# A fused attention, routing and MLP kernel: the first tile's operands built in place, v loaded in longer rows, and six matmuls ahead of the first scores

## The diff under test

The first tile's seven operands (n = 0) are written by GpSimd straight into the ring's slots. They are still stored to the scratch array for later units, from there, but the first tile's loads are gone, and TensorE waits on GpSimd's builds. The arrays that shared those slots move: q_raw, k_raw and bias into `y`'s memory, spread and den_turned behind probs. Stores of tile 0 have a semaphore of their own, and the second tile's loads wait for it. v is laid out on the host so that a block needs two loads in place of four, with 2048-byte rows in the large one. Six matmuls of `ones` with `ones` into mix_bank come ahead of attention's first scores.

```diff
+        first_out = sem("first_out")
         def operand(n, q):
-            g = PRODUCTS * n + q
+            if n == 0:
+                return first_out, 16 * PRODUCTS
+            g = PRODUCTS * (n - 1) + q
             return op_out[g % 2], 16 * (g // 2 + 1)
+        def home(n, q):
+            return ring[:, BUILD[q], :, :, :] if n == 0 else staged[:, (PRODUCTS * (n - 1) + q) % 2, :, :, :]
...
-        PIECES = {10: ((0, 0), (0, 1)), 11: ((0, 2),), 12: ((0, 3),), 13: ((0, 4), (0, 5)), 14: ((0, 6), (1, 0), (1, 1)),
-                  15: ((1, 2),)}
+        PIECES = {11: ((0, 0), (0, 1)), 12: ((0, 2), (0, 3)), 13: ((0, 4), (0, 5)), 14: ((1, 0), (1, 1)),
+                  15: ((0, 6), (1, 2))}
...
             def store_operand(n, q):
...
+                landed = first_out if n == 0 else op_out[(PRODUCTS * (n - 1) + q) % 2]
                 sp.dma_start(scratch[n // PAIR_TILES][n % PAIR_TILES, BUILD[q], :, :],
-                             staged[:, g % 2, :, :, :].rearrange("p s c n -> p (s c n)").bitcast(F32)).then_inc(op_out[g % 2], 16)
+                             home(n, q).rearrange("p s c n -> p (s c n)").bitcast(F32)).then_inc(landed, 16)
             def load_slot(p, t, i, mlp=0, built=None):
...
+                if isinstance(p, int) and p == 1:
+                    sp.wait_ge(first_out, 16 * PRODUCTS)
...
-                for h in range(2):
-                    sp.dma_start(vv[:, buf, 0:QT_N - 1, h, :],
-                                 v[m, 0:whole, h * D:(h + 1) * D].rearrange("(t p) d -> p t d", p=PART)).then_inc(v_in[buf], 16)
-                    sp.dma_start(vv[0:S % PART, buf, QT_N - 1, h, :],
-                                 v[m, whole:S, h * D:(h + 1) * D]).then_inc(v_in[buf], 16)
+                sp.dma_start(vv[:, buf, 0:QT_N - 1, :, :].rearrange("p t h d -> p (t h d)"), v[m, :, :]).then_inc(v_in[buf], 16)
+                sp.dma_start(vv[0:S % PART, buf, QT_N - 1, :, :].rearrange("p h d -> p (h d)"),
+                             v_rest[m, :, :]).then_inc(v_in[buf], 16)
...
             load_w1(1)
-            sp.wait_ge(bias_ok, 1)
-            sp.wait_ge(scored, 3 * BLOCKS)
-            for i in (P1, P2, P6, P3, P5):
-                load_slot(0, 0, i, built=0)
-            for q in range(3, 5):
-                store_operand(1, q)
-            sp.wait_ge(biased, ALL)
-            load_slot(0, 0, P7, built=0)
-            load_slot(0, 0, P4, built=0)
-            for q in range(5, PRODUCTS):
+            for q in range(3, PRODUCTS):
                 store_operand(1, q)
...
             def make_operand(n, q):
...
-                if g >= 2:
-                    pool.wait_ge(op_out[g % 2], 16 * (g // 2))
-                nc.gpsimd.tensor_copy(staged[:, g % 2, 0, :, :], src).then_inc(op_hi, 1)
+                to = home(n, q)
+                if n == 0 and i == P1:
+                    pool.wait_ge(bias_ok, 1)
+                if n and g >= PRODUCTS + 2:
+                    sent, count = operand(n, q - 2) if q >= 2 else operand(n - 1, q + PRODUCTS - 2)
+                    pool.wait_ge(sent, count)
+                nc.gpsimd.tensor_copy(to[:, 0, :, :], src).then_inc(op_hi, 1)
...
+            pe.wait_ge(ones_ok, 1)
+            for n in range(6):
+                nc.tensor.matmul(mixes[:, 0:PART], ones[:, :], ones[:, :], start=True, stop=True)
             for n in range(-4, ALL):
                 stage(n)
...
                     pe.wait_ge(w1_ok, PRODUCTS * u + i + 1)
-                    pe.wait_ge(ring_in[i], 16 * (p + 1))
+                    if isinstance(p, int) and p == 0:
+                        pe.wait_ge(op_ok, BUILD.index(i) + 1)
+                    else:
+                        pe.wait_ge(ring_in[i], 16 * p)
```

More of the change, by code:

```diff
@@ L98, in pt_slots, with build @@
     return out
-def build(nc, qT, kT, v, wg, wA, wB, out):
+def build(nc, qT, kT, v, v_rest, wg, wA, wB, out):
     ctx = ExitStack()
@@ L156, in build @@
         outside = share("outside", [PART, 2 * PART], F32)
[L157 to L161, removed]
         last_at = y_at + 4 * (ROWS - PAIR_ROWS) * DM
@@ L164, in build @@
         vv = share("vv", [PART, 2, QT_N, 2, D], F32)
-        spread = share("spread", [LANES + 2 * QT_N, QT_N, 2, D], F32R)
-        den_turned = share("den_turned", [LANES + 2 * QT_N, PART], F32R)
+        q_raw = share("q_raw", [PART, 2, S], F32)
+        k_raw = share("k_raw", [PART, 2, S], F32)
+        bias = share("bias", [PART, H, 2 * PART], F32)
         share = region(last_at, y_at + y_size)
@@ L170, in build @@
         probs = share("probs", [PART, 4, 2, 2 * PART], F32)
+        spread = share("spread", [LANES + 2 * QT_N, QT_N, 2, D], F32R)
+        den_turned = share("den_turned", [LANES + 2 * QT_N, PART], F32R)
         share = region(hl_at, hl_at + h_size)
@@ L268, in store_operand @@
             def store_operand(n, q):
-                g = PRODUCTS * n + q
-                sp.wait_ge(op_ok, g + 1)
+                sp.wait_ge(op_ok, PRODUCTS * n + q + 1)
+                landed = first_out if n == 0 else op_out[(PRODUCTS * (n - 1) + q) % 2]
                 sp.dma_start(scratch[n // PAIR_TILES][n % PAIR_TILES, BUILD[q], :, :],
-                             staged[:, g % 2, :, :, :].rearrange("p s c n -> p (s c n)").bitcast(F32)).then_inc(op_out[g % 2], 16)
+                             home(n, q).rearrange("p s c n -> p (s c n)").bitcast(F32)).then_inc(landed, 16)
             def load_slot(p, t, i, mlp=0, built=None):
-                if not isinstance(p, int) or p:
-                    sp.wait_ge(up, PER_TILE * (p - 1) + LAST_USE[i])
+                sp.wait_ge(up, PER_TILE * (p - 1) + LAST_USE[i])
+                if isinstance(p, int) and p == 1:
+                    sp.wait_ge(first_out, 16 * PRODUCTS)
                 if built is not None:
@@ L298, in load_v @@
                     sp.wait_ge(mixed, (m - 1) * NG)
-                whole = S // PART * PART
-                for h in range(2):
-                    sp.dma_start(vv[:, buf, 0:QT_N - 1, h, :],
-                                 v[m, 0:whole, h * D:(h + 1) * D].rearrange("(t p) d -> p t d", p=PART)).then_inc(v_in[buf], 16)
-                    sp.dma_start(vv[0:S % PART, buf, QT_N - 1, h, :],
-                                 v[m, whole:S, h * D:(h + 1) * D]).then_inc(v_in[buf], 16)
+                sp.dma_start(vv[:, buf, 0:QT_N - 1, :, :].rearrange("p t h d -> p (t h d)"), v[m, :, :]).then_inc(v_in[buf], 16)
+                sp.dma_start(vv[0:S % PART, buf, QT_N - 1, :, :].rearrange("p h d -> p (h d)"),
+                             v_rest[m, :, :]).then_inc(v_in[buf], 16)
             load_pair(0)
@@ L477, in make_operand @@
                     src = {P1: a11, P2: a12, P4: a22}[i]
-                if g >= 2:
-                    pool.wait_ge(op_out[g % 2], 16 * (g // 2))
-                nc.gpsimd.tensor_copy(staged[:, g % 2, 0, :, :], src).then_inc(op_hi, 1)
+                to = home(n, q)
[5 more added lines that the diff above has]
+                nc.gpsimd.tensor_copy(to[:, 0, :, :], src).then_inc(op_hi, 1)
                 pool.wait_ge(op_hi, g + 1)
-                nc.gpsimd.tensor_tensor(staged[:, g % 2, 1, :, :], src, staged[:, g % 2, 0, :, :].bitcast(F32),
+                nc.gpsimd.tensor_tensor(to[:, 1, :, :], src, to[:, 0, :, :].bitcast(F32),
                                         ALU.subtract).then_inc(op_ok, 1)
@@ L503, in _ @@
                 w2_chunk(0, c)
-            for m in range(8, BLOCKS):
-                for n, q in PIECES.get(m, ()):
+            for n in range(2):
+                for q in range(PRODUCTS):
                     make_operand(n, q)
-            for q in range(3, PRODUCTS):
-                make_operand(1, q)
             for q in range(3):
@@ L584, in mix @@
                 if part == 0:
-                    pe.wait_ge(v_in[m % 2], (m // 2 + 1) * 64)
+                    pe.wait_ge(v_in[m % 2], (m // 2 + 1) * 32)
                     if m:
@@ L1268 @@
     half = w1.shape[2] // UF
+    whole = S // PART * PART
     arrays = {
@@ L1272 @@
         "kT": k.transpose(0, 1, 3, 2).reshape(B * PAIRS, PART, S),
-        "v": v.reshape(B, PAIRS, 2, S, D).transpose(0, 1, 3, 2, 4).reshape(B * PAIRS, S, 2 * D),
+        "v": v.reshape(B, PAIRS, 2, S, D)[:, :, :, :whole].reshape(B, PAIRS, 2, QT_N - 1, PART, D)
+              .transpose(0, 1, 4, 3, 2, 5).reshape(B * PAIRS, PART, (QT_N - 1) * 2 * D),
+        "v_rest": v.reshape(B, PAIRS, 2, S, D)[:, :, :, whole:].transpose(0, 1, 3, 2, 4).reshape(B * PAIRS, S - whole, 2 * D),
         "wg": inputs["moe_w_gate"].reshape(KC, PART, E).transpose(1, 0, 2).reshape(PART, KC * E),
```

## The computation

```python
# q, k, v: (4, 8, 576, 64) float32
scores = q @ k.T / 8 + bias            # bias = -slope[h] * |i - j|
scores = where((i - j >= 0) & (i - j < 128), scores, -1e9)
attn = softmax(scores)
x = (attn @ v) -> (2304, 512)          # heads side by side
P = exp(x @ w_gate - max); 8 rounds of: rows to sum 1, columns to sum N / E
x = sum over 8 experts e of P[:, e] * (relu(x @ w1[e]) @ w2[e])   # d_ff 1024
h = x @ w_in                           # d_ff 2048
out = (h * cos(h)) @ w_out             # (2304, 512)
```

## The kernel as it stood

| what | value |
|---|---|
| measured time, median of 3 | 2031.43 us |
| the profiled execution's own time | 2025.73 us |
| its span | 2023.9 us, mean granted clock 0.999 |
| TensorE busy (matmul) | 2005.4 us, 99% |
| VectorE, ScalarE, GpSimd busy | 49%, 34%, 34% |
| chain that ended last | PE 97%, DVE 2%, issue 1% |
| TensorE waits for the first `q_raw` | 4.7 us |
| TensorE "issue" before ring products, 0 to 150 us | 2.6 us in 2, longest 2.4 |
| DMA share, 130 to 140 us | 1.01, 415 GB/s |
| loads of v | 32 of 128 KB, rows of 256 bytes |

### One profiled run, no edit

How to read it: one execution, slowest core, us unless ns; L and a number is a source line. 1 busy time by engine, 2 the same in 40 slices (tenths; PEclk the granted TensorE clock), 3 DMA queues, 4 the chain that set the end, 5 groups by cost and what they waited for, 6 DMA issues and landing times.

```text
span 2023.9 us, 32714 instructions
## 1 busy us (share of the span) xinstructions
PE 2005.4 (99%) x10806; PEld 1792.0 (89%) x10806; DVE 996.2 (49%) x2088; ACT 690.7 (34%) x1657; POOL 680.3 (34%) x643
## 2 busy tenths in 40 slices
PE   8999999999999999999999999999999999999999
PEld 6769889899899899898998998998989888898998
DVE  7854555454343443443443434434434357666666
ACT  7752222122122222221221222222212354665655
POOL 4566414142322224141423222241414697423210
PEclk9999999999999999999999999999999999999999
DMA  5586655464554553554635545535546578644643
GB/s 167 176 315 260 253 200 206 163 259 162 206 227 166 213 228 149 229 204 164 259 152 216 224 166 216 222 152 232 198 170 259 204 306 308 249 186 184 238 161 150
DMA packets 99146, 424.97 MB, mean 210 GB/s; under 512 B 28432, under 2 KB 28432, under 8 KB 93968
## 3 DMA queue, kind: packets, MB, share of 16 engines
q1 hardware_dynamic: 99088, 424.20, 54.7%
HBM read 386.42 MB, written 37.75 MB: 210 GB/s over the span
## 4 chain that ended last, share of the span: by engine, by line
PE 97%; DVE 2%; issue 1%; ACT 0%; POOL 0%; DVEq 0%; ACTq 0%; POOLq 0%
PE bank L651 33%; PE bank L668 32%; PE mix_bank L668 16%; PE mix_bank L651 9%; PE mix_bank L594 2%; PE bank L577 2%; PE bank L556 2%; DVE h_lo L1214 0%; PE bank L613 0%; PE bank L685 0%; DVE h_turn L1200 0%; DVE bias L1044 0%; PE bank L724 0%; DVE h_gate L1207 0%; DVE y L1143 0%
## 5 line engine op out<-in xcount | busy, mean ns | idle before, releaser
L651 PE MATMUL bank<-ring,w 128*128 128x384 f32 x3960 | 723.3, 335 | 5.0 <-issue 2.6
L651 PEld LDWEIGHTS bank<-ring,w 128*128 128x128 f32 x3960 | 691.4, 188 | 12.8 <-issue 4.1
L668 PE MATMUL bank<-w,h_hi 128*128 128x512 f32 x1920 | 592.6, 390 | 0.0
L829 ACT ACTIVATE h_turn<-bank 128x384 f32<-128x384 f32 x360 | 176.3, 490 | 1023.5 <-PE bank L651 1022.2
L668 PEld LDWEIGHTS bank<-w,h_hi 128*128 128x128 f32 x1920 | 359.4, 188 | 72.4
L668 PE MATMUL bank<-w,h_lo 128*128 128x512 f32 x960 | 374.8, 390 | 0.0
L668 PE MATMUL mix_bank<-w,h_hi 128*128 128x512 f32 x960 | 297.1, 391 | 1.9 <-DVE h_lo L1214 1.8
L433 POOL CAST w<-raw 128x512 fp32r<-128x512 f32 x80 | 51.9, 649 | 618.4 <-PE bank L651 618.4
L1120 DVE SCALAR_TENSOR_TENSOR h_lo<-bank,h_hi 128x384 fp32r<-128x384 f32 x288 | 159.5, 554 | 155.9 <-ACT h_hi L834 151.3
L1143 DVE SCALAR_TENSOR_TENSOR y<-bank,route,y 128x512 f32 x168 | 120.3, 750 | 197.0 <-PE bank L668 195.6
L651 PE MATMUL mix_bank<-ring,w 128*128 128x384 f32 x1080 | 216.6, 334 | 0.0
(11 more groups left out here) (118 smaller groups left out, 1759.3 us busy)
## 6 DMA issues: line engine op xcount, KB each, us to landing
ring<-operands SPq DMA_DIRECT2D x420, 768.0 KB, 8.1
operands<-staged SPq DMA_DIRECT2D x42, 768.0 KB, 4.8
raw<-in_wA SPq DMA_DIRECT2D x20, 1024.0 KB, 10.4
raw<-in_wB SPq DMA_DIRECT2D x20, 1024.0 KB, 6.1
k_raw<-in_kT SPq DMA_DIRECT2D x16, 288.0 KB, 2.9
q_raw<-in_qT SPq DMA_DIRECT2D x16, 288.0 KB, 3.3
out<-y SPq DMA_DIRECT2D x18, 256.0 KB, 2.4
vv<-in_v SPq DMA_DIRECT2D x32, 128.0 KB, 2.9
```

The lines of the kernel that those rows point to most:

```text
L651: last = nc.tensor.matmul(bank[4 * f + PRODUCT_BANK[i]][:, 0:TOK], w1[:, i, w, c, fs], ring[:, i, x, c, :], start=(c == 0 and s == 0 and i ...
L668: last = nc.tensor.matmul(bank[Y_BANK[SUB * j + n]][:, :], h[:, j, f, ns], w2[:, w, f, :], start=(f == order[0] and s == 0), stop=(f == or ...
L829: nc.scalar.activation(h_turn[:, j, f, :], bank[src][:, 0:TOK], ACT.Copy, scale=scale).then_inc(kept, 1)
```

## Measured

Change in run time: -0.41%.

| | before | after |
|---|---|---|
| median of 6 executions each | 2031.82 us (2029.20 to 2033.21) | 2023.07 us (2020.83 to 2023.97) |
| profiled execution's own time | 2025.73 us | 2020.83 us |
| its span | 2023.9 us | 2019.0 us |

The ratio is 0.9959, with a 95% interval from 0.9947 to 0.997: the kernel became faster by 0.41%. The medians differ by 8.75 us (8.3 by the ratio), but the two profiled executions by only 4.9. The forecast was 2027.0 us with a range of 2023.8 to 2029.8, so the gain is about twice the forecast one and the time lies under the range.

The account below looks back on a forecast made before the run. TensorE was taken to bound the kernel nearly throughout, busy for 99% of the span. At the switch, 4.2 us plus 0.1 to 0.4 from later products made about 4.4 us, so 2027.0 us, range 2023.8 to 2029.8.

Parts of the forecast that it names:

- where the time goes: Switch from attention to first tile: TensorE's hole of 2.40 us at 132.77 is the wait for the first ring load.
- why two products were slow: First tile's first two products, 1.69 and 2.26 us against 1.14 later: granted clock 0.50 from 136 to 138, behind the idle stretch.
- the size of the switch: From attention's end at 132.77 to the second product's end, 6.5 us where 2.3 are needed; about 4.4 us gained in all.
- the wait term: TensorE's hole at 132.77, ahead of the first tile's first product: 2.40 us, gone once the first tile's loads are removed.
- slow products: First tile's first two products, 1.69 and 2.26 us, should take 1.14 each once the clock stays full.
- 0.1 to 0.4 behind them: Products behind the first two, at 1.26 us: 0.1 to 0.4 us more gain if quieter DMA engines help them.
- the ones bring nothing: Start of attention: six matmuls of ones gain nothing, as VectorE's bias and ScalarE's exponentials lead until TensorE from 11.05.
- The feared loss from them: Early attention: ones, then idle until q lands, leave the clock low; one of two losses of 2 to 4 us.
- v's rows bring nothing: Attention: the shorter v loads gain nothing, since it is TensorE's own chain with v in time.
- the second tile's operands are in time: Second tile: its loads have the whole first period of some 30 us to land.
- a way to a slower kernel: Low clock in early attention plus tile 1's stores delaying second tile's operands: about 2034 us; chance of slower 0.06.

## Looking back

### Why the prediction had the right mechanism and half the gain

**The main cause.** The gain comes from the first tile's operands being built in the ring's slots, which takes the loads and the wait for them off the switch from attention to the first tile. With that part of the change alone the kernel took 2024.32 us, 6.9 us less than before by the ratio (interval 4.3 to 9.5); the whole change gives 8.3 on the same scale (6.1 to 10.8). In the profiled pair TensorE idled 2.40 us at 132.77 us and then ran two products in 3.95 us; now they follow at once and take 2.31.

**Right: where the time goes.** The prediction said that the hole is the wait for the first ring load. In the profile before, that load landed at 135.1 us and the first product began at 135.17. With one 1 MB load of weights moved behind the ring loads, and nothing else, the first load landed 5.6 us after its issue in place of 7.7, the first hole was gone (in part because attention ended later in that execution) and the kernel was 2.6 us faster (0.8 to 4.5).

**Right: why two products were slow.** It put them down to the clock, granted at 0.50 from 136 to 138 us behind the idle stretch. With the hole filled by twelve matmuls, those products took 1.30 and 1.28 us at a granted clock of 1.00, under full DMA engines (share 1.02 to 1.03). The granted clock after the change is 1.00 there. The Trainium skill, page "TensorE: Matmul & The Clock Gate", section "Part 1: The HAM clock gate (the "warmup" mystery)", describes two levels, with idleness lowering the clock and activity raising it; the traces agree, 1.69 and 2.26 us for a product at or near the low level against 1.3 at the high one.

**Wrong: the size of the switch, the wait term above all.** The forecast gain of about 4.4 us was 2.4 us of hole, 1.8 of slow products and 0.1 to 0.4 behind them, all from one execution. For that execution the sum is right: the profiled pair differs by 4.65 us at the switch, 4.23 of it up to the end of the second product and 0.42 behind it. But its 2025.73 us lay under all six timed executions (2029.20 to 2033.21), and under all 41 measured later (lowest 2025.99); that it came out so short was chance. In another trace with the old loads (the six matmuls of ones the only addition, 2030.75 us, near the usual time before) the first hole was 4.09 us in place of 2.40, a second of 1.21 stood ahead of the fifth product, and the switch cost 7.3 us more than the new one. The spans of four traces, taken apart (us):

| trace | attention ends | from there to the gate's matmuls | rest of the span |
|---|---|---|---|
| before | 132.77 | 11.80 | 1879.3 |
| before, with the six matmuls of ones | 134.35 | 14.45 | 1880.2 |
| after | 132.81 | 7.15 | 1879.0 |
| the ring slots alone | 134.32 | 7.12 | 1881.2 |

The second and the fourth trace end attention within 0.03 us of each other, so the start plays no part between them: their spans differ by 6.4 us, 7.3 of it at the switch and 1.0 the other way behind it. The first and the third both had attention end 1.5 us earlier; the first had a short switch on top, which is why the profiled pair shows only 4.9 us. The new switch hardly varies, 7.12 to 7.16 us in four traces; the old one took 11.80 and 14.45. Only the smaller size was counted. What makes the wait larger in one execution than in another was not isolated. The rows show that in the larger case the first ring load was issued 1.7 us later (129.08 against 127.41), behind an attention that ended 1.6 later, and took 9.3 us to land against 7.7.

**Wrong in the same step: one wait where there is a row of them.** The prediction took the first load as the bound. The loads follow one another on full DMA engines, and it was the fifth that set the pace: in all four traces with the old loads the fifth product began within 0.2 us of the fifth load's landing, in the profile before too (143.2 and 143.29 us). So closing the first hole alone gives part or all of the time back later. With the weights' load moved there was 1.18 us of waiting ahead of the fifth product. With the first hole filled by matmuls there were 0.83 us ahead of the second and 2.08 ahead of the fifth, no gain at all (ratio 1.0002, interval 0.9993 to 1.0011), and a slow stretch behind them. Taking the loads out removes all of these at once. The Trainium skill, page "DMA: Bandwidth & Descriptors", section "Where 436 GB/s comes from", gives 435 GB/s as the ceiling of the ports to SBUF and about 358 as the bound of transfers between HBM and SBUF. The loads and stores here are such transfers, on one core, and the trace with the ones alone moved 402 to 433 GB/s in seven of the eight two-microsecond windows from 132 to 148 us: under the first figure, and over the second.

**What part the clock has.** From 132 to 160 us the granted clock is 0.94 in each of the four traces with the old loads and 1.00 in each of the four with the new. The missing 0.06 of 28 us is 1.7 us of full-speed time, near the 1.8 that the prediction had for slow products. But it doesn't add to the waits as the prediction's sum has it: while the fifth load is on its way, slow products before it cost nothing, as the run with the filled hole shows. How much of the 6.9 us is clock and how much is wait stays open.

**Right: the ones bring nothing.** Alone they gave a ratio of 1.0005 (0.9996 to 1.0013), and the kernel after without them took 2023.09 us against 2023.07 with them, each measured beside its own executions of the kernel before. They do shorten the first scores, from 3.36 to 2.45 us, off the path. The feared loss from them is not shown either; at most 2.6 us fits the interval.

**Not refuted: v's rows bring nothing.** Without the ones, the ratio is 0.9966 with short rows and 0.9965 with long ones. With the ones, short rows gave 0.9973 (0.9963 to 0.9983) and long ones 0.9959 (0.9947 to 0.997), measured beside other executions. A gain of up to about 3 us is neither shown nor excluded.

**Right: the second tile's operands are in time.** TensorE has no wait for a ring load of the second tile in the kernel after; the only waits on its list over 1 us are 2.2 for ScalarE and 1.7 for VectorE, spread over the whole span, and those of the first 11 us. The second tile's seven loads were issued from 146.56 to 160.30 us, and its products began at 171.55. The late operands that the prediction named as part of a way to a slower kernel did not show.

### What to carry to other kernels

Set the profiled execution's own time beside the timed ones before a sum is made of its rows: when it lies below all of them, a wait on a full DMA queue in it may be shorter than usual (2.40 us here, 4.09 and 1.21 in an execution of usual length), and the range must reach to the larger side. When a wait belongs to a row of transfers, ask for the arrival of each, and for the one that ends last; filling or shortening the first gap moved the wait to a later one here, while building the data where it is used removed them all. Matmuls that only keep the clock up brought nothing in either place, because the work behind them waited for something else.

### What the runs showed that was not expected

The start of attention has two forms in the eight traces, one of each kernel. At 11.04 us TensorE comes back from an idle stretch of 1.0 to 1.7 us, its wait for the first `probsT`. In the profiles of before and after, the granted clock stays at 1.00 behind it. In the six other traces the matmuls behind it were slow for 3.5 to 7 us, and attention ended 1.5 to 2.9 us later (134.3 to 135.7 us against 132.77 and 132.81). In five of them the granted clock shows it, with 0.50 to 0.66 as the mean of 11 to 16 us; in the sixth, with the weights' load moved, that window says 1.00 although the durations are as slow. The timeline of the ring slots alone shows it, where the kernel after had 0.93 and 1.07 us for the same two lines:

```profile
11.04 0.76 PE L576 MATMUL bank<-ident,probs 128*128 128x128 f32 x3 [1.67 <-ACT probsT L812]
11.73 1.66 PE L555 MATMUL bank<-k_raw,q_raw 64*128 64x128 f32 x8
13.31 1.69 PE L576 MATMUL bank<-ident,probs 128*128 128x128 f32 x8
```

Two of those six have the ones ahead of the scores and four don't, so the ones don't prevent it. Nor does it belong to one kernel: up to the switch, the kernels with the weights' load moved and with the hole filled are the kernel before, which had the other form. How often each form comes in the timed executions is not known, so part of the spread of the times may be this. The Trainium skill, page "TensorE: Matmul & The Clock Gate", section "Part 1: The HAM clock gate (the "warmup" mystery)", says that the number of slow matmuls at a start differs from run to run of one kernel; these traces, though behind an idle stretch and not at the kernel's start, fit that, with none to some 7 us of slow matmuls behind 1.0 to 1.7 us of idling.

The granted clock of the first microseconds can't be taken from the windows. They give 1.00 for 4 to 10 us before the change, yet four scores at 8.31 us took 0.91 us where the same four at 16.52 took 0.54. The durations are what tells a slow engine there.
